# Expert weights loaded in four transfers, and the first w2 after the first gather

## The diff under test

Each weight load becomes four transfers of 512 KB, one for each part of the split, with a semaphore of its own, and ScalarE waits for each part. For the first expert of the first MoE, w2 is issued only when the first gather of x has landed. GpSimd no longer waits for the second gather inside `gather_x`; that wait stands behind the four parts of w2's low half.

```diff
-        raw1_loaded = [sem(f"raw1_loaded{m}") for m in range(2)]
-        raw2_loaded = [sem(f"raw2_loaded{m}") for m in range(2)]
+        raw1_loaded = [[sem(f"raw1_loaded{m}_{p}") for p in range(4)] for m in range(2)]
+        raw2_loaded = [[sem(f"raw2_loaded{m}_{p}") for p in range(4)] for m in range(2)]
...
-            def load_weights(m, j, w1, w2):
+            def load_weights(m, j, w1, w2, rows_first=False):
 
                 sp.wait_ge(w1_lo[m], j * WP + WP)
                 settle(sp)
-                sp.dma_start(raw1[:], w1.rearrange("(c p) f -> p c f", p=P)).then_inc(raw1_loaded[m], 16)
+                for p in range(WP):
+                    sp.dma_start(w1_part(raw1, p), w1[p * P:(p + 1) * P]).then_inc(raw1_loaded[m][p], 16)
                 sp.wait_ge(w2_lo[m], j * WP + WP)
+                if rows_first:
+                    sp.wait_ge(gathered, 16)
                 settle(sp)
-                sp.dma_start(raw2[:], w2.rearrange("(c p) f -> p c f", p=P)).then_inc(raw2_loaded[m], 16)
+                for p in range(WP):
+                    rows = w2[p * (F // WP):(p + 1) * (F // WP)]
+                    sp.dma_start(w2_part(raw2, p), rows.rearrange("(c p) f -> p c f", p=P)).then_inc(raw2_loaded[m][p], 16)
...
-            def load_turn(e):
+            def load_turn(e, rows_first=False):
                 number, first, end = order_of(sp, e, NUMBER, FIRST, END)
                 with sp.If(end > first):
-                    load_weights(0, e, w1a[number], w2a[number])
-
-            load_turn(0)
+                    load_weights(0, e, w1a[number], w2a[number], rows_first)
+
+            load_turn(0, True)
...
-                pool.wait_ge(gathered, t * 16 + 16)
-
...
             gather_x(1)
             for p in range(WP):
                 low_w2(0, 0, p)
+            pool.wait_ge(gathered, 32)
...
             def high_w1(m, j, p):
-                if p == 0:
-                    act.wait_ge(raw1_loaded[m], j * 16 + 16)
+                act.wait_ge(raw1_loaded[m][p], j * 16 + 16)
                 act.copy(w1_part(w1h, p), w1_part(raw1, p)).then_inc(w1_hi[m], 1)
 
             def high_w2(m, j, p):
-                if p == 0:
-                    act.wait_ge(raw2_loaded[m], j * 16 + 16)
+                act.wait_ge(raw2_loaded[m][p], j * 16 + 16)
                 act.copy(w2_part(w2h, p), w2_part(raw2, p)).then_inc(w2_hi[m], 1)
```

## The computation

```python
x = attention(q, k, v)            # 4 x 8 heads, seq 768, head_dim 64, window 128, 4 sinks
x = x -> (3072, 512)
# first MoE: 8 experts, D = 512, F = 1024
e_idx = argmax(x @ w_gate + modality_bias[modality_id])
for e in range(8):
    out[mask] = gate_w[mask] * (relu(x[mask] @ w1[e]) @ w2[e])
# second MoE: greedy by falling logit, capacity 3072 / 8 per expert
for e in range(8):
    out[mask] = relu(x[mask] @ w1[e]) @ w2[e]
```

## Baseline

| | before |
|---|---|
| median time, us | 1072.7 |
| profiled execution: own time, us | 1071.98 |
| profiled execution: span, us | 1070.2 |
| TensorE busy, us (share) | 950.5 (89%) |
| VectorE busy, us | 596.6 (56%) |
| ScalarE busy, us | 460.6 (43%) |
| GpSimd busy, us | 504.2 (47%) |
| DMA moved | 114.02 MB, mean 107 GB/s |
| w1a and w1b loads, 2048 KB, issue to landing | 8.4 us (median) |
| w2a and w2b loads, 2048 KB, issue to landing | 11.0 us (median) |

### Its profile

One profiled execution on the slowest core, in us unless ns is written; L12 is line 12 of the kernel. 1 busy time (PEld: TensorE's weight loads), 2 busy tenths in 40 slices (PEclk: granted clock), 3 DMA queues, 4 the chain that ended last, 5 costly groups with the idle time before them and its releaser, 6 DMA issues.

```text
span 1070.2 us, 21503 instructions
## 1 busy us (share of the span) xinstructions
PE 950.5 (89%) x6502; PEld 814.3 (76%) x6503; DVE 596.6 (56%) x1893; ACT 460.6 (43%) x1019; POOL 504.2 (47%) x464
## 2 busy tenths in 40 slices
PE   5999999999578999988999984349999999997897
PEld 4898898998466888867888863248778787896896
DVE  3767766766754655665566573775556555551110
ACT  5776777676242333352333351024343343443431
POOL 8445445444052222235222243047686676866751
PEclk9999999999668999999999997559999999999999
DMA  5555565564363111115111111234332433325300
GB/s 144 143 151 145 135 161 140 133 162 113 119 220 122 42 47 40 40 40 196 40 40 49 40 30 35 90 129 156 109 118 99 173 145 114 109 109 191 134 30 30
DMA packets 56930, 114.02 MB, mean 107 GB/s; under 512 B 7616, under 2 KB 24128, under 8 KB 56896
## 3 DMA queue, kind: packets, MB, share of 16 engines
q1 hardware_dynamic: 47680, 86.19, 26.6%
q0 software_dynamic: 9216, 27.39, 7.2%
HBM read 93.52 MB, written 20.04 MB: 106 GB/s over the span
## 4 chain that ended last, share of the span: by engine, by line
PE 72%; issue 7%; DMA 6%; POOL 6%; DVE 4%; DVEq 3%; POOLq 1%; ACT 1%; ACTq 0%; SPq 0%
PE ps_bank L1010 5%; PE ps_bank L1026 5%; PE ps_bank L1027 4%; PE ps_bank L1028 4%; PE ps_bank L859 4%; PE ps_bank L857 4%; PE ps_bank L858 4%; PE ps_bank L876 4%; PE ps_bank L878 4%; PE ps_bank L877 4%; PE ps_bank L749 3%; PE ps_bank L1012 3%; PE ps_bank L1011 3%; PE ps_bank L738 3%; POOL sb_w2l L614 3%
## 5 line engine op out<-in xcount | busy, mean ns | idle before, releaser
L1493 DVE CUSTOM_DVE_ANT_0 sb_moved<-ps_bank,sb_gate_row 128x512 bf16<-128x512 f32 x208 | 131.0, 686 | 77.7 <-ACT ps_bank L1148 75.8
L1069 ACT ACTIVATE sb_probs<-sb_masked,sb_neg_max 128x260 f32<-128x260 f32 (+1 forms) x192 | 94.3, 491 | 66.5 <-DVE sb_neg_max L1269 60.5
L526 POOL TENSOR_TENSOR sb_kl<-sb_k_raw,sb_kh 128x768 fp32r<-128x768 f32 x32 | 58.6, 1831 | 119.9 <-ACT sb_kh L1082 119.7
L614 POOL TENSOR_TENSOR sb_w2l<-sb_w_raw,sb_w2h 128x1024 fp32r<-128x1024 f32 x44 | 108.6, 2484 | 9.5 <-ACT sb_w2h L1125 7.0
L857 PE MATMUL ps_bank<-sb_w1h,sb_xh 128*128 128x512 f32 x208 | 87.3, 420 | 9.1 <-DVE sb_w1l L1475 7.5
L1010 PE MATMUL ps_bank<-sb_xh,sb_w1h 128*128 128x384 f32 x256 | 94.3, 368 | 0.5 <-DVE sb_xl L1556 0.5
L1269 DVE CUSTOM_DVE_ANT_0 sb_masked<-ps_bank,sb_mask 128x260 f32<-128x260 f32 (+1 forms) x192 | 75.7, 401 | 33.6 <-PE ps_bank L738 31.3
L667 POOL TENSOR_TENSOR sb_w1l<-sb_w_raw,sb_w1h 128x1024 fp32r<-128x1024 f32 x32 | 76.2, 2407 | 38.5 <-ACT sb_w1h L1120 38.4
L1012 PE MATMUL ps_bank<-sb_xh,sb_w1l 128*128 128x384 f32 x256 | 86.8, 339 | 0.0
L876 PE MATMUL ps_bank<-sb_w2h,sb_hh 128*128 128x512 f32 x208 | 86.0, 414 | 0.9 <-issue 0.9
L1011 PE MATMUL ps_bank<-sb_xl,sb_w1h 128*128 128x384 f32 x256 | 86.7, 339 | 0.0
(11 more groups left out here) (310 smaller groups left out, 2490.3 us busy)
## 6 DMA issues: line engine op xcount, KB each, us to landing
sb_w_raw<-w1b SPq DMA_DIRECT2D x8, 2048.0 KB, 8.4
sb_w_raw<-w2b SPq DMA_DIRECT2D x8, 2048.0 KB, 11.0
sb_q_raw<-qT SPq DMA_DIRECT2D x64, 192.0 KB, 3.5
sb_k_raw<-kT SPq DMA_DIRECT2D x64, 192.0 KB, 3.6
sb_v<-v_tiles SPq DMA_DIRECT2D x32, 192.0 KB
x_rows<-sb_x_pair SPq DMA_DIRECT2D x16, 384.0 KB, 3.6
sb_w_raw<-w1a SPq DMA_DIRECT2D x3, 2048.0 KB, 8.4
sb_w_raw<-w2a SPq DMA_DIRECT2D x3, 2048.0 KB, 11.0
```

What stands on the lines that cost most here:

```text
L614: pool.tensor_tensor(w2_part(w2l, p), w2_part(raw2, p), w2_part(w2h, p).bitcast(F32), ALU.subtract).then_inc(w2_lo[m], 1)
L1493: dve.tensor_tensor_reduce(product_rows[:, x], y_shown[:], gate_row[:, x], 1.0, 0.0, ALU.mult, ALU.add, logits_sum[:, x:x + 1])
```

## On the chip

Run time went down by 0.69%.

The changed kernel takes 1065.87 us (median of 4 runs, 1064.19 to 1067.27), the kernel before 1073.12 us (4 runs, 1071.68 to 1074.34). The ratio is 0.9931, with a 95% interval of 0.9916 to 0.9945: faster by 6 to 9 us.

The account below looks back on a forecast made before the run. The prediction took TensorE to be starved at the start of the first MoE, by a DMA, then by GpSimd. Its sum was 1072.7 - 4.8 (first MoE) - 1.1 (second MoE) = 1066.8 us, range 1063.8 to 1070.6.

Parts of the forecast that it names:

- the first term: Start of the first MoE: GpSimd makes w2's low half sooner, the first store of y starts earlier, gaining 4.8 us.
- Holding w2 until the first gather has landed: Start of the first MoE: gather lands near 299.8, up product starts some 3.3 us earlier, w2's first quarter takes 3.5 us.
- TensorE's own order has slack there.: Start of the first MoE: TensorE's order moves by 3.3 us but has slack, so the gain there is 4.8 us.
- Quarters bring nothing at the later loads.: Weight loads after the cold ones: landed long before use, so quarters gain nothing; the extra issues sit on SyncE.
- The start of the second MoE: Expert 0's cold load: the gather, which also needs the slots, comes about 1.1 us earlier, not the full 4 us.
- The strongest way to the other side: First MoE: loads delay the second gather, stopping TensorE and delaying the store of y; about 1072 us, no separate chance given.

## Afterwards

### Why the prediction was right, and where it was not

The prediction gave 1066.8 us, the kernel takes 1065.87. Its sum was 4.8 us at the start of the first MoE and 1.1 us at the start of the second. The total holds, in part by luck: the way on which the first term was to be gained is not the one on which it was gained, and a term was left out.

The main cause has two parts. First, GpSimd no longer waits for the second gather of x before it makes the low half of w2, so the first store of y goes out earlier: with that edit alone the kernel took 1069.88 us against 1073.11 us. Second, weights arrive in quarters, which shortens the stores of y that run beside a load and starts the second MoE 0.9 us earlier: with that alone it took 1067.8 us against 1073.5 us. By their intervals the first is worth 2.5 to 4.8 us and the second 2.7 to 6.8 us, so neither is shown to be the larger. Both together, without the hold of w2, gave 1066.51 and 1066.83 us, which is the whole effect and less than the sum of the two: both shorten the way to the same first rows of y. On one chip the moved wait added 1.3 us to the quarters (1067.80 to 1066.51 us), and the quarters 3.1 us to the moved wait (1069.88 to 1066.83 us). Taking the moved wait out of the full change cost 4 us by the medians (1069.87 us) and 2.4 us by the ratios to the kernel before. Taking the quarters out of it cost all (1073.68 us), more than they are worth by themselves, because the hold then delays the whole of w2. The hold with whole loads and nothing else was not run.

**Holding w2 until the first gather has landed.** The prediction built its 4.8 us on this and on GpSimd's moved wait: a quick gather, an earlier start of TensorE, an earlier w2. The gather did become quick (4.29 us against 7.45). But without the hold the kernel is as fast on the same chip (1066.83 against 1066.13 us, ranges that overlap), so this is the step that failed: an effect of 1 us may hide there, 4.8 us cannot. What the hold gives to the gather it takes from w2: GpSimd was predicted to start on w2's low half at 304.4 us and started at 306.03, because the first quarter was split only at 304.90, where 303.3 had been estimated. (The prediction's working has two small slips: 296.02 and 3.38 make 299.4 and not 299.8, and from 309.37 to 304.4 it is 5.0 us and not 4.8. Neither changes the forecast by more than 0.4 us.) Without the hold it started at 307.07, only 1 us later, its weights long there. And ScalarE, which has to split all of w2 before it takes the first hidden rows, got the last quarter at 309.83 us and reached them at 313.38, though TensorE had run out of other work at 311.22:

```profile
309.83 1.05 ACT L1127 CAST sb_w2h<-sb_w_raw 128x1024 fp32r<-128x1024 f32 x1 [0.97 <-DMA sb_w_raw<-w2a]
313.38 0.60 ACT L1137 ACTIVATE sb_rows_in<-ps_bank 128x512 f32<-128x512 f32 x1 [2.50 <-issue]
...
325.55 0.66 ACT L1150 ACTIVATE ps_bank<-ps_bank,sb_slot_gate 128x512 f32<-128x512 f32 x1 [4.46 <-PE ps_bank L882]
```

Of these 3.55 us the split takes 1.05; the other 2.50 are marked as issue, time in which the engine waited for nothing that the profile shows. In the code the loads of the expert order into ScalarE's registers and the entry of its loop stand between the two. The other two traces with quarters and the hold have the same 3.55 us (309.32 to 312.87 and 309.26 to 312.81). With whole loads and the hold the four splits ran back to back from 310.61 and the hidden rows followed without a gap at 314.41, so there this work was done beside the splits. In the two traces of the change without the hold the last split ends at 309.3 and 309.6 us, and ScalarE then waits for TensorE's product, to 311.60 and 312.38.

**"TensorE's own order has slack there."** The prediction let TensorE's own order move by 3.3 us and called the rest slack. It had none. TensorE started 2.1 us earlier in the profile (2.8 us counted from the first gather), then stalled 2.81 us for those hidden rows and had a mean granted clock of 0.58 from 312 to 320 us, where the kernel before had 1.00. The last of the rows above shows the outcome: ScalarE no longer waits for the store of y but for TensorE's products. The start of the first MoE, up to the second expert, gave 4.0 and 5.3 us in two traces. That this lies around the 4.8 predicted is luck as far as the way is concerned: the store did go out 4.0 us earlier, but it was no longer what ScalarE waited for.

**The clock was left out.** In the kernel before TensorE idled 4.39 us in tile 1, the second tile of 128 tokens of the first MoE, and then had a granted clock of 0.50 from 330 to 335 us. With the moved wait alone it idled 2.54 us there and stayed at 1.00. In that trace, counted from the first gather, the store goes out 3.0 us earlier than in the kernel before (20.76 against 23.78 us) and ScalarE writes the rows of y 2.9 us earlier, while the stretch up to the second expert is 4.5 us shorter. The other 1.6 us are gained behind that point, where the clock is full instead of half; that the clock gives them is read from these rows and was not tried by itself.

**"Quarters bring nothing at the later loads."** Wrong by about 0.8 us at the next change of expert. There, as at the start of the first MoE, SyncE issues a 2 MB load 0.8 us before GpSimd issues a store of y that ScalarE waits for. After the change of expert the store took 7.9 to 8.1 us in the three kernels with whole loads and 6.9 to 7.3 us in all six traces with quarters; the first store of the first MoE took 8.1 to 8.2 us and 6.6 to 7.6 us. The stretch to the third expert fell from 156.64 to between 155.5 and 155.9 us in all kernels with quarters, and in none of the others. The issue of the four quarters is spread over 1.92 us, so less of the load is ahead of the store; that this is the mechanism fits the rows but was not isolated. No run had quarters with ScalarE waiting for all four at once either, so what the single waits add to the smaller transfers is open. The Trainium skill, "DMA: Bandwidth & Descriptors", section "Queues, rings and completion order", states that each DMA engine takes turns between the queues it has work for, a packet at a time. The trace agrees that a transfer from another queue is slowed and not shut out: a gather of x took 7.45 us beside the loads and 3.38 us alone.

**The start of the second MoE.** 1.1 us predicted. The first gather of rows there went out 17.67 us after the issue of the first expert's w1 instead of 18.59 us, so 0.9 us; in all the kernels with quarters it is 17.7 us, in those without 18.5 to 18.6. Counted from that issue GpSimd itself was done 4.7 us earlier, and the slots became the bound, as the prediction had it; it reckoned 0.2 us too much, since the gather follows the slots by 0.97 us and not by the 0.8 us that its 1.1 us leave.

**The strongest way to the other side** was that loads pile up on the second gather until it stops TensorE. The gather was issued at 303.30, took 6.4 us, and was used at 317.50 us: not a bound. What did stop TensorE was the last quarter of w2, through ScalarE.

The profiled execution shows only 5 us of the 7.25. Of its stretches, the first MoE's first expert gave 4.0 us, the second 0.8, the start of the second MoE 1.0; the attention stage took 0.7 us more. The median gain of 7.25 us is 1.35 us over the 5.9 us of the sum: 0.8 us is the second expert, and 0.4 us is that the kernel before now has a median of 1073.12 us and not 1072.7. A second trace of the same kernel has a span of 1060.5 us, with the last 345 us shorter by 2.8. That stretch scatters between 341.3 and 346.3 us over all nine traces, with no order by kernel to be seen, so I count nothing in it for or against the change; an effect of 1 us there could not be told from the scatter.

### What to carry to other kernels

When an engine issues a transfer and then waits for it before unrelated work, move the wait to the first use: this one line was worth 3.2 us by itself, and 1.3 to 4 us on top of the loads in quarters. Loads that are split in parts anyway can be awaited in parts; this pays at a cold start, and can also pay where the load is not awaited at all, when a small store that is awaited runs beside it (7.1 us instead of 8.1 us here). Holding a large load back to let a small one pass only shifts the wait to whoever needs the large one: here it moved the stall from the gather to ScalarE, gained nothing that could be measured with quarters, and with whole loads cost the full gain of the moved wait (1073.68 against 1069.88 us). A wait also stops what stands behind it in the same engine's program: ScalarE lost not only the 1.05 us of the last split but the 2.50 us of register loads and loop entry that it could otherwise have done ahead of time.

### What the hardware showed that I had not expected

Four transfers of 512 KB moved data as fast as one of 2 MB. From 304 to 312 us, while weights were loading, the changed kernel had 389 GB/s and the same kernel with whole loads 382 GB/s (a gather and the start of the next expert's w1 run in this window too). The last of the four quarters of w2 had landed 8.7 us after the first was issued, the whole transfer 9.9 us after its issue:

```profile
304.00:312.00 8.00, 7.01 (x18) 5.21 (x18) 5.38 (x17) 4.19 (x4) 6.27 (x4) 0.63 1.04 389
```

```profile
304.00:312.00 8.00, 6.96 (x18) 5.25 (x18) 5.77 (x17) 1.39 (x2) 0.96 (x2) 0.62 1.02 382
```

The Trainium skill, "DMA: Bandwidth & Descriptors", section "Measured (HBM→SBUF, 128 partitions, SWDGE, issued from GpSimd)", advises transfers of at least 1 MiB. Its table is of loads issued from GpSimd; here, with several queued one behind another from SyncE, no loss shows at 512 KB.

TensorE's clock after a stall depends on more than the length of the stall. From 330 to 335 us it was 0.50 after 4.39 us of idling in tile 1 and 0.82 after 3.25 us, and it stayed at 1.00 after 2.54 us. But with the wait put back it was 0.66 there after only 1.89 us. At the stall in tile 0 of the changed kernel, 2.81 us before 314.03, it was low for the next five microseconds, as it had been low in most of the stretch before (0.63 from 304 to 312 us); in the second trace of the same kernel that stall was longer, 3.70 us, and the four transposes behind it still took 0.66 us, near the 0.60 us of the full level, before the clock fell for about 3 us (matmuls 0.43 us apart from 314.80 us). So none of these lengths can be taken as the one at which the clock falls.
